# Attention and two expert layers on one core: loads of a chunk spread over a row tile, routing steps and norms one slot or more later, expert bounds read one by one

## What was changed

The loads of the next chunks, which stood ahead of the loop or together in one step, are issued in separate steps. In the routing the step `ranks` on TensorE, `exponent` on ScalarE, `places` on VectorE and the scatter on GpSimd each move one slot later; `norms` moves from slot 10 to 16. Splitting the first top-1 expert's weights skips two steps (16 and 17), and one more low part, in the last tile, goes to VectorE. Each engine reads one expert bound at a time at that expert's turn, TensorE's first one later in its tile. The scatter of result rows computes its index ahead of its wait for the rows.

```diff
+    NORM_SLOT = 16
+    TOP_SLOTS = (13, 14, 15, 18, 19, 20, 21, 22)
     def low_by_vector(n):
-        return n >= EARLY and inverting(n - 2)
+        return n >= EARLY and (inverting(n - 2) or n - 2 == SPT * (NT - 1) + ROUTE + 11)
 # sync
-        load_kn(1)
         for n in range(RB, RB + 2):
             load_raw(n)
-        for j in range(SUB):
-            sp.dma_start(xs[(NT - 1) * P + j * ROWS:NT * P + j * ROWS, :], zrow[:, :]).then_inc(xs_zero, 16)
...
         load_p(1)
-        load_v(1)
-        for hh2 in range(2):
-            load_q(sp, 1, hh2)
         for n in range(NSTEP):
...
                 load_raw(n + RB)
...
-            if s == 1 and t + 2 < NC:
-                load_kn(t + 2)
-                load_k(t + 2)
-                load_squares(t + 2)
-            if a == 17 and t + 2 < NC:
-                load_v(t + 2)
-                for hh2 in range(2):
-                    load_q(sp, t + 2, hh2)
+            if t == 0:
+                if s == 0:
+                    load_v(1)
+                if s in (2, 4):
+                    load_q(sp, 1, (s - 2) // 2)
+                if s == 6:
+                    load_kn(1)
+                if s in (7, 8):
+                    for j in range(2 * (s - 7), 2 * (s - 7) + 2):
+                        sp.dma_start(xs[(NT - 1) * P + j * ROWS:NT * P + j * ROWS, :], zrow[:, :]).then_inc(
+                            xs_zero, 16)
+            if t + 2 < NC:
+                late = 8 if t == 0 else 0
+                if s == 1 + late:
+                    load_squares(t + 2)
+                if s == 4 + late:
+                    load_k(t + 2)
+                if s == 7 + late:
+                    load_kn(t + 2)
+                if a == 16:
+                    load_v(t + 2)
+                if a in (19, 21):
+                    load_q(sp, t + 2, (a - 19) // 2)
 # gpsimd
-            if t >= 1 and s == ROUTE + 9:
+            if t >= 1 and s == ROUTE + 10:
...
                 scatter(t - 1)
 # scalar
-                if s == ROUTE + 7:
+                if s == ROUTE + 8:
                     exponent(t - 1)
 # vector
-                if a == 10:
+                if a == NORM_SLOT:
                     norms(t + 2)
-                if s == ROUTE + 8:
+                if s == ROUTE + 9:
                     places(t - 1)
 # tensor
-                if s == ROUTE + 7:
+                if s == ROUTE + 8:
                     ranks(t - 1)
 # top-1 experts
-    def first_tiles(eng):
-        return [eng.value_load(starts[0:1, e:e + 1], min_val=0, max_val=MOST_TILES) for e in range(E2 + 1)]
+    def first_tile(eng, e):
+        return eng.value_load(starts[0:1, e:e + 1], min_val=0, max_val=MOST_TILES)
 # on SP, ACT, DVE and PE
-        first = first_tiles(act)
+        first = [0, first_tile(act, 1)]
         with act.Fori(HEAD, first[1]) as g:
             plain_tile(g)
         for e in range(1, E2):
+            first.append(first_tile(act, e + 1))
 # on PE, in tile 3
-            if place == "up 0 done":
+            if place == "down 0 done":
                 pe.wait_ge(r_start, 1)
-                first.extend(first_tiles(pe))
+                first.extend((0, first_tile(pe, 1)))
 # scatter_rows
-        pool.wait_ge(yo_ok, g + 1)
         wait_apart(pool, passed["pool"], out_ok, 16 * g)
         nc.gpsimd.tensor_copy(idx_s[:, :], slot_of(g, 0)).then_inc(idxs_ok, 1)
         wait_apart(pool, passed["pool"], idxs_ok, g + 1)
+        wait_apart(pool, passed["pool"], yo_ok, g + 1)
```

More of the change, by code:

```diff
@@ L680, in scalar @@
                     x_root(t - 1)
-                if s == ROUTE + 7:
+                if s == ROUTE + 8:
                     exponent(t - 1)
-            if t == NT - 1 and 12 <= s < 12 + NF:
-                top_high(s - 12)
+            if t == NT - 1 and s in TOP_SLOTS:
+                top_high(TOP_SLOTS.index(s))
             if t == NT - 1 and s == SPT - 1:
@@ L1070, in vector @@
                         keep_head()
-            if t == NT - 1 and 12 <= s < 12 + NF:
-                top_low(s - 12)
+            if t == NT - 1 and s in TOP_SLOTS:
+                top_low(TOP_SLOTS.index(s))
             if t == NT - 1 and s == SPT - 1:
@@ L1459, in top_sync @@
         sp.wait_ge(r_start, 1)
+        first = [0, first_tile(sp, 1)]
         for part in scattered:
             sp.wait_ge(part, 16 * NS // 2)
-        first = first_tiles(sp)
         def load_tile(g, row):
@@ L1477, in load_raw @@
                 sp.dma_start(rawT[:, f, :], w_top[e, f]).then_inc(rawT_in[f], 16)
-        load_slots(0)
-        load_slots(1)
-        for e in range(2, E2):
+        for e in range(E2):
+            if e:
+                first.append(first_tile(sp, e + 1))
             load_slots(e)
-            load_raw(e)
+            if e >= 2:
+                load_raw(e)
         for beyond in range(2):
@@ L1615, in top_vector @@
         dve.wait_ge(r_start, 1)
-        first = first_tiles(dve)
+        first = [0, first_tile(dve, 1)]
         with dve.Fori(HEAD, first[1]) as g:
@@ L1619, in top_vector @@
         for e in range(1, E2):
+            first.append(first_tile(dve, e + 1))
             if e + 1 < E2:
@@ L1705, in top_tensor @@
         for e in range(1, E2):
+            first.append(first_tile(pe, e + 1))
             pe.wait_ge(w2_ok, NF * e - FH)
```

## The program it belongs to

```python
k_n = k / (norm(k) + 1e-6)                      # q, k, v: (4, 8, 768, 48), fp32
for t in range(S):                              # delta rule, one state (48 x 48) per head
    y[:, :, t] = q_t @ state
    v_old = state^T k_t
    state = state + beta_t * outer(k_t, v_t - v_old)
x = y as rows (3072, 384)
p = domain_probs / (sum + 1e-9)                 # soft experts, E = 4, F = 1024
out = sum over e of p[:, e] * (relu(x @ w1[e]) @ w2[e])
x = out                                         # top-1 experts, E = 8, F = 1024
logits = normalised(x) @ normalised(expert_emb).T / tau
e = argmax(logits);  gate = softmax(logits)[e]
out[rows of e] = gate * (relu(x[rows of e] @ w1[e]) @ w2[e])
```

## Where the time went without the edit

| what | value |
| --- | --- |
| time, median of 3 (lowest, highest) | 1341.4 us (1341.03, 1344.28) |
| profiled execution: its time, its span | 1348.2 us, 1346.4 us |
| PE busy | 1277.4 us (95%) |
| DVE, ACT, POOL busy | 704.1, 513.4, 578.8 us |
| chain that ended last | PE 83%, DVE 4%, issue 3%, DMA 2% |
| mean granted clock of TensorE | 0.973 |
| one raw weight block | 384 KB, 3.1 us from issue to landing (median) |
| QP, vN, kN, kT, sq of a chunk | 2 x 512, 768, 768, 1024, 768 KB |

### Profiler output for the unedited kernel

One profiled execution on the slowest core, in us unless ns is written; L12 is line 12 of the kernel. 1 busy time (PEld: TensorE's weight loads), 2 busy tenths in 40 slices (PEclk: granted clock), 3 DMA queues, 4 the chain that ended last, 5 costly groups with the idle time before them and its releaser, 6 DMA issues.

```text
span 1346.4 us, 29525 instructions
## 1 busy us (share of the span) xinstructions
PE 1277.4 (95%) x12132; PEld 1070.9 (80%) x12132; DVE 704.1 (52%) x1149; ACT 513.4 (38%) x876; POOL 578.8 (43%) x624
## 2 busy tenths in 40 slices
PE   5779999999999999999999999999999989999997
PEld 5767878878778887788877887888778878888886
DVE  8735574556745466454664537522373355534442
ACT  3313433344423443234432344333443344534442
POOL 2374234854239442394435934344355223232322
PEclk7799999999999999899999999999999999999998
DMA  7163224533255332553325333245343304634410
GB/s 256 58 191 101 80 80 138 172 111 68 80 137 180 103 80 79 127 180 103 80 74 137 109 92 72 79 114 196 113 102 120 118 30 159 199 135 128 139 38 29
DMA packets 69313, 154.40 MB, mean 115 GB/s; under 512 B 12305, under 2 KB 28600, under 8 KB 67784
## 3 DMA queue, kind: packets, MB, share of 16 engines
q1 hardware_dynamic: 63976, 141.04, 35.3%
q0 software_dynamic: 4352, 10.45, 2.4%
q10 hardware_dynamic: 864, 1.18, 0.5%
HBM read 139.59 MB, written 11.28 MB: 112 GB/s over the span
## 4 chain that ended last, share of the span: by engine, by line
PE 83%; DVE 4%; issue 3%; DMA 2%; POOL 1%; ACT 1%; SPq 1%; DVEq 0%; POOLq 0%; ACTq 0%
PE bank L1318 10%; PE bank L1319 9%; PE bank L1320 9%; PE bank L1305 9%; PE bank L1307 9%; PE bank L1306 9%; PE bank L1637 7%; PE bank L1652 3%; PE bank L1659 3%; PE bank L1653 3%; PE bank L1273 2%; PE bank L1232 2%; PE bank L1645 2%; PE bank L1169 1%; DMA raw<-in_w_soft 1%
## 5 line engine op out<-in xcount | busy, mean ns | idle before, releaser
L461 POOL TENSOR_TENSOR wsl<-raw,wsh 128x768 fp32r<-128x768 f32 x134 | 247.1, 1845 | 447.1 <-ACT wsh L591 447.0
L864 DVE SCALAR_TENSOR_TENSOR hl<-bank,hh 128x512 fp32r<-128x512 f32 x192 | 132.5, 690 | 420.7 <-ACT hh L595 420.3
L595 ACT ACTIVATE hh<-bank 128x512 fp32r<-128x512 f32 x192 | 114.8, 598 | 579.9 <-PE bank L1307 579.9
L1318 PE MATMUL bank<-hh,wsh 128*128 128x512 f32 x576 | 237.9, 413 | 2.2 <-DVE tmp L894 1.7
L1305 PE MATMUL bank<-xhl,wsh 128*128 128x512 f32 x576 | 225.5, 392 | 12.6 <-DVE wsl L869 10.7
L1320 PE MATMUL bank<-hl,wsh 128*128 128x512 f32 x576 | 227.1, 394 | 0.0
L1319 PE MATMUL bank<-hh,wsl 128*128 128x512 f32 x576 | 227.0, 394 | 0.0
L1307 PE MATMUL bank<-xhl,wsl 128*128 128x512 f32 x576 | 224.8, 390 | 2.3 <-issue 2.3
L1306 PE MATMUL bank<-xhl,wsh 128*128 128x512 f32 x576 | 225.0, 391 | 0.0
L591 ACT ACTIVATE wsh<-raw 128x768 fp32r<-128x768 f32 x192 | 160.6, 838 | 26.5 <-DMA raw<-in_w_soft 26.3
L1305 PEld LDWEIGHTS bank<-xhl,wsh 128*128 128x128 f32 x576 | 108.7, 189 | 36.3 <-DVE wsl L869 11.1
(11 more groups left out here) (206 smaller groups left out, 1947.4 us busy)
## 6 DMA issues: line engine op xcount, KB each, us to landing
raw<-in_w_soft SPq DMA_DIRECT2D x192, 384.0 KB, 3.1
rawT<-in_w_top SPq DMA_DIRECT2D x64, 384.0 KB, 5.4
QP<-in_q SPq DMA_DIRECT2D x12, 512.0 KB, 9.6
pb<-p_scratch SPq DMA_DIRECT2D x24, 256.0 KB, 3.6
kT<-in_k SPq DMA_DIRECT2D x5, 1024.0 KB, 7.0
vN<-in_vn SPq DMA_DIRECT2D x6, 768.0 KB, 7.9
kN<-in_kn SPq DMA_DIRECT2D x6, 768.0 KB, 10.1
sq<-in_ks SPq DMA_DIRECT2D x5, 768.0 KB, 8.4
```

What stands on the lines that cost most here:

```text
L461: nc.gpsimd.tensor_tensor(wsl[:, n % WB, :], raw[:, n % RB, :], f32(wsh[:, n % WB, :]), ALU.subtract).then_inc(wlp_ok, 1)
L595: nc.scalar.activation(hh[:, n % 2, :], ps_h[n % 2][:, :], ACT.Relu).then_inc(hi_ok, 1)
L864: nc.vector.scalar_tensor_tensor(out=hl[:, n % 2, :], in0=ps_h[n % 2][:, :], scalar=0.0, in1=f32(hh[:, n % 2, :]), op0=ALU.max, op1=ALU.su ...
L1318: nc.tensor.matmul(o, wsh[:, w, cols], hh[:, n % 2, :], start=(f == 0), stop=False)
```

## Timing with the edit

Change in run time: -2.2%.

| | before | after |
| --- | --- | --- |
| time, median (lowest, highest), 4 runs each | 1342.8 us (1341.0, 1349.6) | 1315.7 us (1312.4, 1316.8) |
| ratio of the times, 95% interval | | 0.9778 [0.9757, 0.9800] |
| span of the profiled execution | 1346.4 us | 1315.1 us |
| PE busy | 1277.4 us (95%) | 1273.0 us (97%) |
| mean granted clock | 0.973 | 0.979 |

A forecast was written before the change was run, and what follows sets the result against it. TensorE is busy 95% of the span, so only its waits and their clock cost can be won: 10 + 2 + 5 + 1.5 + 3 + 2.5 + 2 - 2 = 24 us, giving 1318 us, between 1309 and 1331.

The forecast's parts named there:

- the loads: SP's load order: 10 us at the loop's start, 2 us of clock, 3 us of gaps near the Gram products.
- the routing steps: Ranks' wait for VectorE in the loop: one slot later hides nearly all, 5 us, plus 1 to 2 us of clock.
- the bounds of the experts: Top-1 tile 3: one read remains of nine, 2.5 us; shorter SP and VectorE reads 2 us; boundary reads lose 2 us.
- The start of the loop: TensorE's 10.7 us wait for a low weight part: 10 us won with fewer loads ahead, 2 us more of clock.
- The gaps near the Gram products: Gaps of 4.5 and 2.3 us where vN and both QP are issued together: spreading loads wins half, 3 us.
- The ranks: Ranks' 5.3 us wait for VectorE, 3.1 in one tile: one slot hides 5 us, plus 1 to 2 us of clock.
- Later norms and transfers are off the path: Moving norms and transfers later was taken to cost nothing; no term in the sum.
- the strongest way to the other side: Boundary reads drain TensorE, 21 us; norms hold Gram products 2 us in four tiles; half the first gain stays: about 1346 us.

## Review

### Why the prediction was right, and where its terms were off

The forecast was 1318 us, 24 us less, from a sum over TensorE's waits. Measured were 1315.7 us, 27 us less by the medians and 30 by the ratio (26.9 to 32.6). The mechanisms were right, but that the sum came so near is in part luck, as its terms were off in both directions: the loads were forecast at 15 us and won 17.6 when moved alone, the routing steps at 6.5 us and were worth about 4, the bounds of the experts at 2.5 us and won 6.3 alone.

**The main cause is the order of the loads.** With the loads alone moved the kernel won 17.6 us of the 30 (ratio 0.9869). They act in two places. At the start of the loop a raw weight block stood behind 4.3 MB of other loads and took 17.7 us to land, and TensorE waited 10.7 us; with only the three loads of chunk 2 moved out of the way, the block landed after 11.8 us and the wait was 2.4 us. Around the Gram products (TensorE's part in preparing a later chunk) three loads of together 1.8 MB, issued in one step, kept all DMA engines full for 10 us, and the packets with TensorE's own instructions came late; with these three put together again in the changed kernel it lost about 11 us (ratio 0.9861 against 0.9778) and the gaps were back.

**The start of the loop: 10 us and 2 us of clock were forecast.** Right by the two profiles, which differ by about 11 us there. But the size of this wait varies: it was 8.0 us, not 10.7, in another execution of the same loads. With only the three loads of chunk 2 moved, which left 2.4 us of the wait, the kernel won 6.5 us, which fits a wait of 8 us more than one of 10.7. The term rests on the profile of one execution, and that one was 5 us above the median, so 12 us is rather too much.

**The gaps near the Gram products: 3 us were forecast, half of those listed.** The mechanism was named only as a possibility, crowded DMA that delays instructions, and halved for doubt. All of it came: 11.9 us by the times of the steps in the two profiles, as the list's 4.5 and 2.3 us leave out what each gap costs behind it, at the lower clock. This size varies, too: in two other executions with these loads as before the same stretches lost 7.0 and 7.4 us. By either figure this term is more than a factor of two too small.

**The ranks: 5 us, and 1 to 2 us of clock.** The wait went from 5.3 to 0.2 us, as forecast. What the sum missed is that the scatter moves with the ranks. Behind each scatter DMA packets of 3 KB take up to 5.5 us instead of 0.12, and one slot later this fell on two fetches of TensorE's instructions: 3.6 and 4.5 us lost at slot 17 of tiles 2 and 3. With the four routing steps put back the kernel was some 4 us slower (2.3 by the medians), not the 6.5 that were forecast, and the two gaps were gone. With the scatter alone moved away the two gaps also went, and one of 4.3 us came where it then stood. So the scatter's place sets these gaps. That it does so by delaying a fetch is what the packets show at slot 17 (the one due at matmul 7695 came at 7756); at the gap of 4.3 us no late packet is to be seen, and its way is open.

**The bounds of the experts: 2.5 us and 2 us won, 2 us lost at the boundaries.** The loss did not come: no wait at an expert's boundary is in TensorE's list up to the last expert, and its wait there for VectorE (1.8 us, 1.4 before) is 0.4 us longer. The 2 us taken off for it were the wrong step of this term. Alone this part won 6.3 us. It takes away the gap of 3.1 us, most of the waits of 1.0, 0.6 and 1.0 us behind it and a stretch at the lower clock level (0.95 over 37 us, 1.00 without them). Its pieces (one bound at a time, TensorE's first read later, the index ahead of the wait for the rows) were not tried apart.

**"Later norms and transfers are off the path" was right for them, but left out tile 5.** Its four listed steps are 5.2 us shorter. Some 2 us of this stay when the routing steps are put back, in slots 15 and 18: there the first top-1 weights skip two steps and VectorE takes one low part. The two were not tried apart.

The parts timed alone, 17.6 for the loads, 6.3 for the bounds and 4 for the routing steps, make 28 us, each uncertain by 2 to 4 us. Of the strongest way to the other side (21 us at the experts' boundaries, 8 for the norms, half of the first gain) nothing happened. By its own prices it would have ended near 1350 us rather than the 1346 named: 1318 + 19 (21 less the 2 already counted) + 8 + 5. The runs show no drain at the boundaries, no wait for the norms, and at the loop's start TensorE waited no more than 0.7 us for a weight block, with the loads moved in between.

### What to carry to other kernels

Where one program issues all loads, count the megabytes ahead of the next block that an engine is about to need, and issue the rest one load in a step, early enough for its use. A gap that the profile puts down to nothing, in a stretch of many small matmuls, is worth a look at the instruction packets: an engine that runs through 256 instructions in a few microseconds can stop, as here, when a large group of loads, or a scatter, is in flight at that time. Before moving a scatter, look at what will be fetched 4 to 10 us behind it, and judge a wait's size by more than one execution.

### What the runs showed of the hardware

- TensorE's instructions arrive in packets of 16384 bytes, most of which take 0.9 to 1.7 us. In the seven gaps of the two loops TensorE went on 2.2 to 3.3 us after a late packet had started. A late one costs more than its gap: 2.78 us idle made a step 4.5 us longer, since a stretch at the lower clock level (1.2 GHz, granted 0.5) follows.
- After the four indirect writes of a tile's row numbers into the table, the slowest data packets of 3 KB take 3.2 to 5.5 us (median of all: 0.12), for 1 to 9 us on end, and the engines are full at a fraction of their rate (44 GB/s with a share of 1.04). This comes behind the scatters of all five tiles in the loop, in the kernel before and in the changed one, and begins 3 to 4.4 us behind the end of the last write (in the fifth tile of the changed kernel earlier, 4 us behind the first). No other data packet in the loop takes over 2 us. The records of the scatter's own packets, of 64 bytes, show 0.02 us each. Why it holds the others up is open; no run here tells. The Trainium skill (DMA: Bandwidth & Descriptors, Specifications) says that transfers below 512 B are done by read-modify-write; these packets are that small, but no run here shows that this is the cause.
- The Trainium skill (Runtime: NRT & Kernel Launch, Instruction fetch mechanics) calls the fetch hidden behind the rate at which instructions are issued. In most stretches here it is; near the stretches of small products it was not, with gaps of 0.6 to 2.8 us.
